# Linear attention into two gated MLPs: the first two w3 tiles multiplied in whole fp32, and the prologue's loads, turns and small steps in another order

## The chip, the cores and the metric

The kernel runs on one core of a Trainium2 chip. The metric is the device time of one execution in microseconds (us). Five engines work beside each other: TensorE (PE, matrix products into PSUM), VectorE (DVE), ScalarE (ACT), GpSimd (POOL) and SyncE (SP, which here only starts transfers). ScalarE also starts transfers, in the order of its own program. Each engine runs its program in order, and they wait for each other only by semaphores.

## The reference

```python
# r, k, v: 4 batches, 8 heads, 768 tokens, 48 dims; w, u: 8 x 48
for t in range(S):
    cur = np.einsum('bhd,bhe->bhde', u[None] * kt, vt)
    y[:, :, t] = np.einsum('bhd,bhde->bhe', rt, state + cur)
    state = w[None, :, :, None] * state + np.einsum('bhd,bhe->bhde', kt, vt)
x = y.transpose(0, 2, 1, 3).reshape(3072, 384)
h = ((x @ w1) * (x @ w2)) @ w3          # w1, w2: 384 x 1024, w3: 1024 x 1024
x = h @ w_out                           # 1024 x 384
h = x @ w_in                            # 384 x 2048
out = (h * np.cos(h)) @ w_out2          # 2048 x 384
```

## The kernel before

**The products.** Since nothing stands between w3 and w_out, the kernel multiplies these two first: w34 = w3 @ w_out, in eight tiles of 128 rows (index `ft` or `f`, 0 to 7). Nearly all products are made of a high and a low part: ScalarE rounds an fp32 tile to fp32r (the high part), VectorE or GpSimd subtracts it from the tile (the low part), and TensorE multiplies low by high, high by low and high by high into the same bank, three matmuls for one. The products of the attention itself are of plain fp32 operands.

**The stages.** After a prologue (up to the first `up_a`), eight steps of 384 tokens run the first MLP; the attention of later tokens runs between their matmuls. Then six groups of 512 tokens run the second MLP. TensorE is the engine that all of this is arranged around.

**The prologue** does two things at once.

1. Eight tiles of w34. Tile `ft` of w3 is loaded into `w3_raw` (two buffers, `start_w3`, L655), rounded on ScalarE (`w3t_high`, L660), its low part made on VectorE (`w3t_low`, L907), multiplied on TensorE with w_out's parts `wo_h`, `wo_l` (L1226, L1229, L1232, 24 matmuls), and the result is split again (`w34_high` L666, `w34_low` L912). Tile ft can be loaded once `w3t_low(ft - 2)` is done. w_out comes in four pieces of 2 x 128 rows (`start_piece`, `piece`, 0 to 3; GpSimd makes the low parts of pieces 2 and 3); pieces 4 and on are w1 and w2 in columns.
2. The attention of the first three chunks of 128 tokens, whose result is the first x. A `burst(m, n)` (L1090) makes on TensorE the scores and the sums of k v of chunk m, and the output y of chunk n. It needs for chunk m: `kT_sc`, `rT_sc` (VectorE, `scale_dims`, L833), `k_sc` (GpSimd, `scale_k`, L424), v. For y of chunk n it needs the masked scores and the states (VectorE, `take_sums`, L878), which need the decayed states (GpSimd, `decay_states`, L455) and the diagonal of the scores (GpSimd, `diagonal`, L446, from z, which VectorE sums in `sum_kur` from what GpSimd multiplied in `times_u` and `times_r`). On TensorE the bursts stand thus: `burst(0, None)` ahead of tile 2; `burst(1, 0)`, `burst(2, 1)`, `burst(None, 2)` in the middle (after t = 3) of tiles 3, 4 and 5.

**The turn of y.** x must have its features on the partitions, and the heads of y stand elsewhere. So y goes through DRAM: ScalarE copies it out of PSUM (`copy_y`, L619; `burst(.., n)` may only begin once y of chunk n - 1 is copied) and stores one half, SP stores the other half and, when both have landed, loads it back as `x_raw` (`turn_over`, L367). ScalarE and VectorE split it (`x_high`, `x_low`), and `up_a(0, 0, 0)` waits for all three chunks (L1273).

**SP's order.** SP also loads k and r in both layouts (`load_krT`, L346, and `load_kr`, L355, two transfers each) and v (`load_v`). Each buffer is double, so the loads of chunk n wait for the use of chunk n - 2. In the loop at L398 SP issues v of chunk n + 2, turns chunk n, then loads k and r of chunk n + 4.

`bursts`, `scaled_at`, `raw_at`, `k_at` and `z_at` are tables that place the later chunks in the slots of the eight steps; the change does not touch them.

## Time and profile before

| | us |
|---|---|
| median of 3 runs | 819.29 |
| lowest and highest run | 814.72, 820.82 |
| the profiled execution, its own time | 816.2 |
| its span (what the profile covers) | 814.7 |
| TensorE busy, VectorE, ScalarE, GpSimd | 796.2, 411.8, 376.1, 357.2 |
| first matmul of the first MLP (end of the prologue) | 61.06 |

The profile counts from the start of the span. A matmul's busy time overlaps the next one's, since its end is modelled: the distance from start to start is what one costs in a row of them. "PEclk" is the granted clock of TensorE as a share of 2.4 GHz. Weight loads (PEld) run beside the matmuls.

### The profile page before, as it was taken

To read this page: it belongs to the slowest core of one execution; us is meant where nothing else is said; L and a number is where in the kernel's file an instruction comes from. 1 tells how busy PE (TensorE), PEld (TensorE's weight loads), DVE (VectorE), ACT (ScalarE), POOL (GpSimd) and SP (SyncE) were. 2 spreads that over 40 slices of the span, in tenths; PEclk is the share of its full clock that TensorE was granted. 3 is DMA by queue.
4 is the path that set the end of the run, shared out by engine and by line. 5 is a ranking of instruction groups with operands and counts; after the bars stand their busy time and mean duration, and the time that the engine had idled before them with its cause. 6 is when DMAs were issued, how large, how long until landed. Compare 5 with 4: busy or idle time off the path is not lost.

```text
span 814.7 us, 16334 instructions
## 1 busy us (share of the span) xinstructions
PE 796.2 (98%) x6724; PEld 716.9 (88%) x6724; DVE 411.8 (51%) x651; ACT 376.1 (46%) x641; POOL 357.2 (44%) x315
## 2 busy tenths in 40 slices
PE   6979999999999999999999999999999999999998
PEld 5879999999999999999998888888888888888886
DVE  7872633333343434322449755555555554554643
ACT  5332322222222222222448766665665765766664
POOL 4753655456554546431124443432432432433432
PEclk9999999999999999999999999999999999999999
DMA  9882524344342425022232001001001001000001
GB/s 307 284 237 84 159 78 124 89 112 123 96 123 76 132 74 142 24 51 78 78 97 78 1 1 40 0 1 39 0 1 39 1 0 40 1 0 20 21 1 39
DMA packets 79054, 58.95 MB, mean 72 GB/s; under 512 B 23297, under 2 KB 72578, under 8 KB 78978
## 3 DMA queue, kind: packets, MB, share of 16 engines
q1 hardware_dynamic: 63554, 46.61, 19.4%
q10 hardware_dynamic: 15424, 11.28, 4.5%
q8 instruction: 53, 0.87, 0.5%
q14 instruction: 23, 0.19, 0.1%
HBM read 48.43 MB, written 9.44 MB: 71 GB/s over the span
## 4 chain that ended last, share of the span: by engine, by line
PE 92%; DVE 2%; POOL 2%; DMA 2%; issue 1%; SPq 0%; ACT 0%; ACTq 0%; POOLq 0%; DVEq 0%
PE p_h L1086 24%; PE p_acc L1086 13%; PE p_a L1086 12%; PE p_b L1086 12%; PE p_out L1300 8%; PE p_out L1301 8%; PE p_out L1304 8%; PE p_y L1105 2%; PE p_x L1100 2%; PE p_x L1096 1%; PE p_y L1111 1%; DMA y_transposed<-yT 1%; POOL ku L436 1%; DVE w3t_l L909 1%; DMA w_raw<-in_moe_w3t 0%
## 5 line engine op out<-in xcount | busy, mean ns | idle before, releaser
L601 POOL TENSOR_TENSOR g_l<-g,g_h 128x512 fp32r<-128x512 f32 x96 | 149.8, 1560 | 241.0 <-ACT g_h L771 241.0
L478 POOL TENSOR_TENSOR g_l<-g,g_h 128x384 fp32r<-128x384 f32 x64 | 72.5, 1132 | 166.8 <-ACT g_h L635 166.8
L1035 DVE TENSOR_TENSOR g<-angle,p_h 128x512 f32<-128x512 f32 x96 | 65.8, 685 | 109.2 <-ACT angle L780 109.2
L1086 PE MATMUL p_h<-y_l,wi_h 128*128 128x512 f32 x288 | 112.1, 389 | 0.0
L1086 PE MATMUL p_h<-y_h,wi_h 128*128 128x512 f32 x288 | 112.1, 389 | 0.0
L1300 PE MATMUL p_out<-g_h,wq_l 128*128 128x512 f32 x288 | 112.1, 389 | 0.0
L1086 PE MATMUL p_h<-y_h,wi_l 128*128 128x512 f32 x288 | 112.1, 389 | 0.0
L1301 PE MATMUL p_out<-g_h,wq_h 128*128 128x512 f32 x288 | 112.0, 389 | 0.0
L771 ACT CAST g_h<-g 128x512 fp32r<-128x512 f32 x96 | 59.7, 621 | 67.1 <-PE p_out L1304 42.4
L635 ACT CAST g_h<-g 128x384 fp32r<-128x384 f32 x64 | 32.9, 513 | 114.8 <-DVE g L893 114.8
L893 DVE TENSOR_TENSOR g<-a_sb,p_b 128x384 f32<-128x384 f32 x64 | 35.2, 550 | 98.2 <-PE p_b L1086 98.2
L776 ACT ACTIVATE angle<-angle 128x512 f32<-128x512 f32 x96 | 60.6, 631 | 49.6 <-DVE angle L1045 49.6
L1304 PE MATMUL p_out<-g_l,wq_h 128*128 128x512 f32 x288 | 80.9, 389 | 0.0
L631 ACT COPY a_sb<-p_a 128x384 f32<-128x384 f32 x64 | 30.7, 479 | 94.6 <-PE p_a L1086 89.2
L1045 DVE SCALAR_TENSOR_TENSOR angle<-turns,angle 128x512 f32<-128x512 int32 x96 | 71.3, 743 | 3.3
L780 ACT ACTIVATE angle<-angle,half_pi 128x512 f32<-128x512 f32 x96 | 69.5, 724 | 3.1
L1086 PE MATMUL p_a<-x_h,w_l 128*128 128x384 f32 x192 | 64.9, 338 | 4.2 <-DVE x_l L898 4.2
L1042 DVE SCALAR_TENSOR_TENSOR angle<-turns,p_h 128x512 f32<-128x512 int32 x96 | 65.4, 681 | 3.0 <-ACT turns L764 3.0
L1086 PE MATMUL p_acc<-g_h,w_l 128*128 128x384 f32 x192 | 66.5, 346 | 0.0
L1086 PE MATMUL p_a<-x_l,w_h 128*128 128x384 f32 x192 | 64.7, 337 | 0.0
L1086 PE MATMUL p_a<-x_h,w_h 128*128 128x384 f32 x192 | 64.7, 337 | 0.0
L1086 PE MATMUL p_acc<-g_h,w_h 128*128 128x384 f32 x192 | 64.3, 335 | 0.0
(104 smaller groups left out, 1719.9 us busy)
## 6 DMA issues: line engine op xcount, KB each, us to landing
kT_raw<-in_k_dims SPq DMA_DIRECT2D x24, 256.0 KB, 3.1
rT_raw<-in_r_dims SPq DMA_DIRECT2D x24, 256.0 KB, 3.4
v_raw<-in_v_tokens SPq DMA_DIRECT2D x24, 256.0 KB, 3.1
k_raw<-in_k_tokens SPq DMA_DIRECT2D x24, 192.0 KB, 2.5
r_raw<-in_r_tokens SPq DMA_DIRECT2D x24, 192.0 KB, 2.9
x_raw<-y_transposed SPq DMA_DIRECT2D x24, 192.0 KB, 2.6
out<-out_sb SPq DMA_DIRECT2D x18, 256.0 KB, 2.0
w_raw<-in_moe_w3t ACTq DMA_DIRECT2D x8, 512.0 KB, 5.0
```

The costliest lines, as they stand in the source:

```text
L478: nc.gpsimd.tensor_tensor(g1_l[:, n % 2, :], g1[:, n % 2, :], g1_h[:, n % 2, :].bitcast(F32), ALU.subtract).then_inc(s_gl, 1)
L601: nc.gpsimd.tensor_tensor(g2_l[:, par, :], g2[:, par, :], g2_h[:, par, :].bitcast(F32), ALU.subtract).then_inc(s_g2l, 1)
L771: nc.scalar.copy(g2_h[:, n % 2, :], g2[:, n % 2, :]).then_inc(s_g2h, 1)
L776: nc.scalar.activation(angle[:, n % 2, :], angle[:, n % 2, :], ACT.Abs).then_inc(s_ang, 1)
L780: nc.scalar.activation(angle[:, n % 2, :], angle[:, n % 2, :], ACT.Sin, bias=half_pi[:, :], scale=-1.0).then_inc(s_sin, 1)
L1035: nc.vector.tensor_tensor(g2[:, n % 2, :], angle[:, n % 2, :], p_h[n % 4][:, :], ALU.mult).then_inc(s_g2, 1)
L1042: nc.vector.scalar_tensor_tensor(out=angle[:, n % 2, :], in0=turns[:, n % 2, :], scalar=-TWO_PI_HI, in1=p_h[n % 4][:, :], op0=ALU.mult, op ...
L1045: nc.vector.scalar_tensor_tensor(out=angle[:, n % 2, :], in0=turns[:, n % 2, :], scalar=-TWO_PI_LO, in1=angle[:, n % 2, :], op0=ALU.mult, ...
L1086: ins = mm(dst, lhs(x), rhs(y), start=first and q == 0 and p == 0, stop=last and q == len(tiles) - 1 and p == 2)
L1300: mm(bank[t][:, :], wq_l[:, f, cols], g2_h[:, f % 2, :], start=f == 0, stop=False)
L1301: mm(bank[t][:, :], wq_h[:, f, cols], g2_h[:, f % 2, :], start=False, stop=False)
L1304: ins = mm(bank[t][:, :], wq_h[:, f, t * P:(t + 1) * P], g2_l[:, f % 2, :], start=False, stop=f == NF2 - 1)
```

## The change

The rows of the new kernel below bear its own line numbers, which are higher by 5 to 47.

- Tiles 0 and 1 of w34 are no longer split. The new `w34_whole` multiplies the loaded fp32 tile of w3 by the loaded fp32 pieces of w_out, 8 matmuls a tile, as soon as they are there. `WHOLE = 2`. The rounding, the low part and the 3 x 8 matmuls of these two tiles are gone. `w3_raw` is now free for tile 2 when tile 0 is multiplied (before: when its low part was made), and `w3t_h`, `w3t_l` are first used by tile 2.
- The pieces of w_out are still split for tiles 2 to 7; GpSimd takes pieces 0 and 1 (before: 2 and 3), VectorE 2 and 3.
- The diagonals of chunks 0, 1 and 2 are made by ScalarE: 8 activations of 128 x 64 for one GpSimd operation of 128 x 512. They have a semaphore of their own.
- GpSimd: `decay_states` is parted into `decay_second(n)` and `decay_first(n + 1)`, and `k_sc` of chunks 1 and 2 comes ahead of u and r of its chunk.
- VectorE: the table of powers comes first, without a w3 tile and pieces between; `scale_dims` is parted in two.
- TensorE: the bursts stand earlier in tiles 3, 4 and 5: after t = 1, 2 and 0 (before: after t = 3 in each).
- SP: y of chunk 0 and 1 is turned with only v between, k and r of chunk 4 are loaded ahead of the turn of chunk 2, and from chunk 5 on k and r are loaded ahead of the turn of chunk n - 2, with v.
- ScalarE: the small steps, the copies of y, x and the loads of w1 and w2 in another order.

```diff
-        sp.wait_ge(s_w3[0], 32)
+        sp.wait_ge(s_krT[0], 32)
...
-        for n in range(NCH):
+        for n in range(HC - 1):
+            load_v(n + 2)
+            turn_over(n)
+        load_krT(4)
+        load_kr(4)
+        turn_over(2)
+        load_v(4)
+        for n in range(HC, NCH):
             if n + 2 < NCH:
+                load_krT(n + 2)
+                load_kr(n + 2)
                 load_v(n + 2)
             turn_over(n)
-            if n + 4 < NCH:
-                load_krT(n + 4)
-                load_kr(n + 4)
...
         def start_w3(ft):
-            if ft >= 2:
-                act.wait_ge(s_wtl, ft - 1)
+            if ft >= 2 * WHOLE:
+                act.wait_ge(s_wtl, ft - 2 * WHOLE + 1)
+            elif ft >= WHOLE:
+                act.wait_ge(s_w34, ft - WHOLE + 1)
...
+        def diagonal(n):
+
+            act.wait_ge(s_z, n + 1)
+            if n >= 2:
+                act.wait_ge(s_y, 2 * (n - 1))
+            for h in range(H):
+                ins = nc.scalar.activation(scores[:, n % 2, h, :], ident_sub[:, :], ACT.Identity, bias=0.0,
+                                           scale=z[:, n % 2, h, :])
+            ins.then_inc(s_diag0, 1)
...
+        half_masks()
+        for i in range(NWO):
+            piece(i)
+        w34_high(0)
         start_w3(2)
...
         w3t_high(2)
         w34_high(1)
+        start_w3(3)
+        act.wait_ge(s_halves, 4)
+        diagonal(0)
+        start_w3(4)
         w3t_high(3)
+        w34_high(2)
+        start_w3(5)
         start_piece(4)
         start_piece(5)
...
+        def w34_whole(ft):
+
+            pe.wait_ge(s_w3[ft], 16)
+            for t in range(NF):
+                if t % 2 == 0:
+                    pe.wait_ge(s_st[t // 2], 16)
+                ins = mm(p_acc[ft][:, 0:DM], w3_raw[:, ft, t, :], A_SLOTS[t // 2][:, t % 2 * DM:(t % 2 + 1) * DM],
+                         start=t == 0, stop=t == NF - 1)
+            ins.then_inc(s_w34, 1)
...
-                if t == 3 and f in (3, 4, 5):
-                    burst(f - 2 if f < 5 else None, f - 3)
+                if (f, t) == (3, 1):
+                    burst(1, 0)
+                elif (f, t) == (4, 2):
+                    burst(2, 1)
+                elif (f, t) == (5, 0):
+                    burst(None, 2)
```

ScalarE's order around the copy of chunk 1's y:

```diff
+        diagonal(2)
         start_w3(6)
+        piece(4)
+        x_high(0, 0, 0)
+        copy_y(1)
         piece(5)
-        start_piece(6)
-        start_piece(7)
-        copy_y(1)
-        x_high(0, 0, 0)
```

TensorE at the start of the program, before. `p_acc0` and `p_acc1` are the banks of tiles 0 and 1; the rows after the last repeat its two in turn until both tiles are done, and then comes `burst(0, None)`.

```order
L1226 MATMUL p_acc0<-wo_h,w3t_h 128x384 x8
L1229 MATMUL p_acc0<-wo_h,w3t_l 128x384 x8
L1245 MATMUL p_a<-ident,kU_table 128x128 x4
L1226 MATMUL p_acc1<-wo_h,w3t_h 128x384 x8
L1232 MATMUL p_acc0<-wo_l,w3t_h 128x384 x8
L1229 MATMUL p_acc1<-wo_h,w3t_l 128x384
L1232 MATMUL p_acc1<-wo_l,w3t_h 128x384
```

And now, up to and with that burst (the rows that write `p_x0` and `p_x1`):

```order
L1282 MATMUL p_acc0<-stage_a,w3_raw 128x384 x6
L1282 MATMUL p_acc0<-stage_more,w3_raw 128x384 x2
L1290 MATMUL p_a<-ident,kU_table 128x128 x4
L1282 MATMUL p_acc1<-stage_a,w3_raw 128x384 x6
L1282 MATMUL p_acc1<-stage_more,w3_raw 128x384 x2
L1138 MATMUL p_x0<-rT_sc,kT_sc 64x64 x8
L1142 MATMUL p_x0<-v_raw,k_sc 64x48 x8
L1138 MATMUL p_x1<-rT_sc,kT_sc 64x64 x8
L1142 MATMUL p_x1<-v_raw,k_sc 64x48 x8
```

48 matmuls of fp32r operands have become 16 of fp32 operands, and nothing in front of them is made by ScalarE or VectorE.

SP around the turns of y of chunks 1 and 2, before: the first row is v of chunk 3, the first store is that of chunk 1, the next four loads are k and r of chunk 5, then v of chunk 4 and the turn of chunk 2.

```order
L365 DMA v_raw<-in_v_tokens 128x512
L338 DMA y_transposed<-yT 48x4x64 x2
L377 ISA
L377 DMA x_raw<-y_transposed 128x3x128
L352 DMA kT_raw<-in_k_dims 128x4x128
L352 DMA rT_raw<-in_r_dims 128x4x128
L360 DMA k_raw<-in_k_tokens 128x384
L360 DMA r_raw<-in_r_tokens 128x384
L365 DMA v_raw<-in_v_tokens 128x512
L338 DMA y_transposed<-yT 48x4x64 x2
L377 ISA
L377 DMA x_raw<-y_transposed 128x3x128
```

And now, again from v of chunk 3 on; the four loads are k and r of chunk 4:

```order
L370 DMA v_raw<-in_v_tokens 128x512
L343 DMA y_transposed<-yT 48x4x64 x2
L382 ISA
L382 DMA x_raw<-y_transposed 128x3x128
L357 DMA kT_raw<-in_k_dims 128x4x128
L357 DMA rT_raw<-in_r_dims 128x4x128
L365 DMA k_raw<-in_k_tokens 128x384
L365 DMA r_raw<-in_r_tokens 128x384
L343 DMA y_transposed<-yT 48x4x64 x2
L382 ISA
L382 DMA x_raw<-y_transposed 128x3x128
```

The four loads that stood between the turns of chunks 0 and 1 are the ones that stand here now; those of chunk 5 and v of chunk 4 have gone behind the turn of chunk 2.

GpSimd after the branch of the slow path, before: the two decays of chunk 0, then chunk 1.

```order
L460 TENSOR_TENSOR decayed1<-state1,decay 128x192
L466 TENSOR_TENSOR decayed0<-state0,decay 128x192
L436 TENSOR_TENSOR ku<-k_raw,u_table 128x384
L443 TENSOR_TENSOR kur<-ku,r_raw 128x384
L429 TENSOR_TENSOR k_sc<-k_raw,k_table 128x8x48
L451 TENSOR_TENSOR scores<-ident_sub,z 128x512
```

And now:

```order
L471 TENSOR_TENSOR decayed1<-state1,decay 128x192
L440 TENSOR_TENSOR k_sc<-k_raw,k_table 128x8x48
L479 TENSOR_TENSOR decayed0<-state0,decay 128x192
L447 TENSOR_TENSOR ku<-k_raw,u_table 128x384
L454 TENSOR_TENSOR kur<-ku,r_raw 128x384
```

`k_sc` of chunk 1 has moved ahead by three operations, and the diagonal (`scores`) has left GpSimd.

## Rows read from the trace of the kernel before

**Rows 1.** The page: busy time of each engine, share of the span, instructions.

```profile
PE 796.2 (98%) x6724; PEld 716.9 (88%) x6724; DVE 411.8 (51%) x651; ACT 376.1 (46%) x641; POOL 357.2 (44%) x315
```

**Rows 2.** The chain of waits, 41 to 62 us: start, length, what.

```profile
50.06 0.60 SPq L338
...
50.71 6.21 DMA y_transposed<-yT
...
57.08 2.71 DMA x_raw<-y_transposed
...
59.82 0.52 ACT x_h L641
...
60.36 0.57 DVE x_l L898
```

**Rows 3.** Busy time by stretch: stretch, length, engines (instructions), granted clock, DMA share, GB/s.

```profile
20.09:56.90 36.81, 34.77 (x528) 33.15 (x528) 31.05 (x41) 13.28 (x20) 27.33 (x24) 1.00 0.88 273
56.90:61.06 4.16, 0.00 (x0) 0.03 (x1) 1.92 (x4) 0.89 (x2) 0.00 (x0) 0.96 0.57 147
61.06:64.08 3.02, 3.02 (x9) 3.02 (x10) 0.33 (x1) 0.00 (x0) 0.00 (x0) 0.50 0.47 166
...
28.32:29.23 0.91, 0.17 (x1) 0.03 (x1) 0.78 (x2) 0.38 (x1) 0.91 (x2) 1.00 0.03 9
35.85:37.20 1.35, 0.17 (x1) 0.03 (x1) 1.35 (x3) 0.28 (x1) 0.70 (x1) 1.00 0.76 262
```

**Rows 4.** TensorE in order of time: start, length, line, out<-in, count, idle before.

```profile
11.02 2.44 PE L1229 MATMUL p_acc<-wo_h,w3t_l 128*128 128x384 f32 x8
13.75 0.66 PE L1245 MATMUL p_a<-ident,kU_table 128*128 128x128 f32 x4 [0.29 <-DVE kU_table L939]
...
17.58 0.34 PE L1232 MATMUL p_acc<-wo_l,w3t_h 128*128 128x384 f32 x1
17.76 0.34 PE L1229 MATMUL p_acc<-wo_h,w3t_l 128*128 128x384 f32 x1
```

**Rows 5.** TensorE, `burst(None, 2)`, in order of time.

```profile
43.90 0.68 PE L1105 MATMUL p_y<-scores,v_raw 64*64 64x64 f32 x16
44.41 0.63 PE L1111 MATMUL p_y<-rT_sc,state 64*64 64x64 f32 x16
```

**Rows 6.** ScalarE and the transfers it starts (ACTq), in order of time.

```profile
5.78 0.83 ACT L653 CAST wo_h<-stage_a 128x768 fp32r<-128x768 f32 x1
...
24.05 0.50 ACTq L658 DMA_DIRECT2D w_raw<-in_moe_w3t  x1
...
28.85 1.05 ACT L664 CAST w3t_h<-w_raw 128x1024 fp32r<-128x1024 f32 x1 [1.92 <-DMA w_raw<-in_moe_w3t]
...
31.75 0.59 ACT L623 COPY yT<-p_y 128x512 f32<-128x512 f32 x1 [1.13 <-PE p_y L1111]
...
42.39 0.51 ACT L641 CAST x_h<-x_raw 128x384 fp32r<-128x384 f32 x1 [2.08 <-DMA x_raw<-y_transposed]
```

**Rows 7.** GpSimd, chunk 1 after the decays, in order of time.

```profile
24.17 2.02 POOL L436 TENSOR_TENSOR ku<-k_raw,u_table 128x384 f32<-128x384 f32 x1
...
27.58 1.45 POOL L429 TENSOR_TENSOR k_sc<-k_raw,k_table 128x384 f32<-128x384 f32 x1
```

**Rows 8.** SP's transfers of two turns, of chunk 0 and of a later one.

```profile
32.37 0.86 SPq L338 DMA_DIRECT2D y_transposed<-yT  x2
37.44 0.43 SPq L377 DMA_DIRECT2D x_raw<-y_transposed  x1
...
119.96 0.83 SPq L338 DMA_DIRECT2D y_transposed<-yT  x2
123.13 0.42 SPq L377 DMA_DIRECT2D x_raw<-y_transposed  x1
```

**Rows 9.** VectorE, the low part of two w3 tiles, in order of time.

```profile
19.84 2.09 DVE L909 TENSOR_TENSOR w3t_l<-w_raw,w3t_h 128x1024 fp32r<-128x1024 f32 x1
...
45.08 1.22 DVE L909 TENSOR_TENSOR w3t_l<-w_raw,w3t_h 128x1024 fp32r<-128x1024 f32 x1
```

More of the change, by code:

```diff
@@ L574, in _ @@
         nc.gpsimd.memset(by_token_end[:, :], 0.0).then_inc(s_by_token, 1)
-        decay_states(0)
-        for n in range(1, 5):
-            times_u(n)
-            times_r(n)
-            scale_k(n)
-            if n in (2, 3):
-                decay_states(n - 1)
-            diagonal(n)
+        decay_second(0)
+        scale_k(1)
+        decay_first(1)
+        times_u(1)
+        times_r(1)
+        scale_k(2)
+        times_u(2)
+        times_r(2)
+        decay_second(1)
+        decay_first(2)
+        times_u(3)
+        times_r(3)
+        decay_second(2)
+        decay_first(3)
+        scale_k(3)
+        diagonal(3)
+        times_u(4)
+        times_r(4)
+        scale_k(4)
+        diagonal(4)
         low(0)
@@ L712, in _ @@
         copy_y(2)
+        x_high(0, 0, 1)
+        start_piece(6)
+        start_piece(7)
         w34_high(5)
         w3t_high(7)
-        x_high(0, 0, 1)
-        start_piece(8)
-        start_piece(9)
         piece(6)
@@ L831, in link, with scaled, scale_k_dims, scale_r_dims @@
             dve.wait_ge(s_chain, steps[0])
[L833 to L847 removed]
+        def scaled(raw, table, n, out):
+            return nc.vector.tensor_tensor(
+                out[:, n % 2, :, :].rearrange("p a (s t) -> p a s t", s=2),
+                raw[:, n % 2, :, :].rearrange("p a (s t) -> p a s t", s=2),
+                table.unsqueeze(2).broadcast_to([P, HP, 2, SUB]), ALU.mult)
+        def scale_k_dims(n):
+            dve.wait_ge(s_krT[n % 2], 32 * (n // 2 + 1))
+            if n >= 2:
+                dve.wait_ge(s_x[0], 2 * (n - 1))
+                dve.wait_ge(s_x[1], 2 * (n - 1))
+            scaled(kT_raw, powers[:, :, SUB - 1::-1], n, kT_sc).then_inc(s_kTs, 1)
+        def scale_r_dims(n):
+            dve.wait_ge(s_krT[n % 2], 32 * (n // 2 + 1))
+            if n >= 2:
+                dve.wait_ge(s_y, 2 * (n - 1))
+            scaled(rT_raw, powers[:, :, 0:SUB], n, rT_sc).then_inc(s_rTs, 1)
         def sum_kur(n):
@@ L953, in _ @@
         nc.vector.tensor_tensor(by_token[:, :], w_range[:, 2:3], w_range[:, 3:4], ALU.add).then_inc(s_checked, 1)
-        sum_kur(0)
+        piece(2)
+        piece(3)
         w34_low(0)
+        scale_k_dims(0)
+        scale_r_dims(0)
         w3t_low(2)
         w34_low(1)
+        sum_kur(0)
         take_sums(0)
+        scale_k_dims(1)
+        scale_r_dims(1)
         w3t_low(3)
-        scale_dims(1)
+        w34_low(2)
         sum_kur(1)
-        w34_low(2)
+        scale_k_dims(2)
         w3t_low(4)
-        piece(4)
         take_sums(1)
-        scale_dims(2)
+        scale_r_dims(2)
         sum_kur(2)
@@ L970, in _ @@
         w3t_low(5)
-        piece(5)
+        piece(4)
         take_sums(2)
         x_low(0, 0, 0)
+        scale_k_dims(3)
         w34_low(4)
         w3t_low(6)
-        scale_dims(3)
+        piece(5)
+        scale_r_dims(3)
+        x_low(0, 0, 1)
         sum_kur(3)
@@ L979, in _ @@
         w3t_low(7)
-        x_low(0, 0, 1)
-        scale_dims(4)
-        sum_kur(4)
+        scale_k_dims(4)
+        scale_r_dims(4)
         piece(6)
-        piece(7)
         w34_low(6)
         x_low(0, 0, 2)
+        sum_kur(4)
+        piece(7)
         w34_low(7)
@@ L1247, in _ @@
         ins.then_inc(s_tabT, 1)
[L1248 to L1260 removed]
+        w34_whole(1)
         burst(0, None)
[L1262 to L1263 removed]
+        for i in range(NWO):
+            pe.wait_ge(*low_done(i))
+        for f in range(WHOLE, NF):
+            pe.wait_ge(s_wtl, f - WHOLE + 1)
             pe.wait_ge(s_w34l, f - 1)
```

101 lines of the change are left out of this document (27 added, 74 removed).

## The prediction

> **What bounds the kernel now.** I read the page first. TensorE is busy 796.2 us of a span of 814.7 [rows 1], so only some 18 us are not its work, and a change that leaves the later matmuls alone can win only where TensorE waits or runs slowly. The table of stretches shows where that is. Between 20.09 and 56.90 us it is busy 34.77 of 36.81; then it stands idle for 4.16; then its first nine matmuls of the first MLP take 3.02 us at a granted clock of 0.50, that is 1.2 GHz, where it had 1.00 (2.4 GHz) before the idle time [rows 3]. Two shorter waits, at 28.32 and 35.85, are those for the second and third burst [rows 3].
>
> The chain of waits says what ends the prologue: not TensorE, but the turn of chunk 2's y. SP starts its store at 50.06, it lands at 56.9, the load back starts at 57.08 and takes 2.71, `x_high` 0.52, `x_low` 0.57 [rows 2], and the first `up_a` starts at 61.06. `burst(None, 2)` had begun at 43.90 [rows 5] and takes about 2.3. So the path from the end of that burst to the first `up_a` is 61.06 - 46.2 = 14.9 us long, and TensorE has 10.5 us of w34 to cover it.
>
> **The change, part by part.** I follow the new order by lengths from the rows. Two of them recur: a matmul of 384 columns costs 0.175 (17.58 to 17.76) [rows 4], a tile of 24 thus 4.2; a burst 1.9 to 2.4.
>
> *Whole tiles.* Removed are 48 matmuls, added 16 of fp32 operands. The nearest rows are the fp32 matmuls of the bursts: 16 of 64 columns in 0.51 us (43.90 to 44.41) [rows 5], 32 ns each, on a quarter of the array. If they run one after another, 384 columns cost 6 x 32 = 0.19; if four run at once, 0.77. I take 0.70, near the second, because 64 x 64 tiles in different quarters have every reason to share the array and a part of the 32 ns may be issue.
> On this the Trainium skill has a rule that speaks against the change. Its page "FP8 and Floating Point Precision", section "TensorE Precision Notes", makes a true fp32 matmul four passes through the array; four passes for the three matmuls of the split product. By it the price is 4 x 0.175 = 0.70, by the lower end of the row's bounds 0.19, which would bring the first burst some 3 us forward.
>
> The tiles start when w3's tile and w_out's first piece are loaded, about 5.8 (ScalarE's cast of that piece starts at 5.78 without a wait) [rows 6]. The clock is low then: eight matmuls from 11.02 take 2.44, 0.305 each [rows 4], near the 3.02 / 9 = 0.34 of the stretch at a granted 0.50 [rows 3]. TensorE now works sooner and without gaps, so I let it be slow until 11: four matmuls at 1.3. Then four at 0.70 to 13.8, the transposes 0.5 (0.66 with the modelled end) [rows 4] to 14.3, tile 1 to 19.9. `burst(0, None)` starts at 19.9, and before at 20.09: no gain. With 0.77 and a low clock until 13 it would be 21.9, with 0.19 about 17, held by k and r of chunk 0. VectorE and ScalarE lose 2 x 2.3 us of casts and low parts; these lie beside the products, so I cost them at nothing.
>
> *Tiles 2 and 3.* They are now loaded later, because `w3_raw` is free only when a whole tile is multiplied. A w3 load takes 4.8 (24.05 to 28.85), the cast 1.05 [rows 6], the low part 1.22 [rows 9]. Tile 2: 13.8 + 0.5 + 4.8 + 1.05 + 1.2 = 21.35, while TensorE is ready at 19.9 + 1.9 = 21.8: hidden. Tile 3: its load starts after ScalarE's `w34_high(1)`, 20.4, and the tile is ready at 27.45; TensorE has finished tile 2 at 26.0. A new wait of 1.45 us. What is queued behind it is all of TensorE, but the burst after it waits for other things anyway.
> A rule of the Trainium skill would make it longer: "GPSIMD Engine Reference", in its table of specifications, says that GpSimd shares VectorE's SBUF interface and that they contend when VectorE has two SBUF inputs. The trace agrees: the same low part took 2.09 at 19.84 beside GpSimd's work and 1.22 at 45.08 [rows 9]. By the rule the wait is 2.3.
>
> *Bursts.* GpSimd made `k_sc` of chunk 1 from 27.58 on, behind `ku` and `kur` (2.02 and 1.34) [rows 7]; now it comes ahead of them, at about 23. So the waits of 0.91 and 1.35 [rows 3], of which GpSimd and VectorE are the cause, should go, and the bursts may stand earlier. `burst(1, 0)`: 27.45 + 6 x 0.175 = 28.5 to 30.85 (before to about 31.6). `burst(2, 1)`: 18 and 9 matmuls later, 35.6 to 38.0. TensorE reaches the place of `burst(None, 2)` after 18 more, at 41.1. Late next is the copy of y of chunk 1, which now stands behind `x_high(0, 0, 0)` on ScalarE. That cast needs y of chunk 0 through DRAM: 30.85 + copy 0.6 [rows 6] + 5.1 from store to load (32.37 to 37.44) [rows 8] + 4.0 for the load + cast 0.5 + copy 0.6 = 41.6. The load is a choice: it took 2.71 [rows 2] and 4.95 (37.44 to 42.39) [rows 6, 8]. So the burst runs from 41.6 to 44.0, 2.2 earlier than before, and the remaining 69 matmuls end at 56.1 (before 56.9).
>
> *The diagonals on ScalarE.* Eight activations of 64 columns against a copy of 512 columns at 0.59 [rows 6]: between 0.6 and 8 x 0.3, I take 1.4 for each chunk. ScalarE is busy 13.28 of 36.81 us here, GpSimd 27.33 [rows 3], so this is hidden on the one and relief on the other. It can only cost where it delays w3's tile 4, which has over 2 us to spare.
>
> *The turns.* SP stores y of chunk 1 at 41.7. From store to load it took 5.1 with the DMA queues full (share 0.88) [rows 3], 7.0 with three loads ahead [rows 2], 3.2 with empty ones (119.96 to 123.13) [rows 8]. Now fewer loads lie there: I take 4.2, so 45.9. Then five starts of transfers at 0.45 (x, and k and r of chunk 4), and the store of chunk 2 goes out at 48.2, before at 50.06. With those four loads, but not v, ahead of it I take 5.1: 53.3. Load 2.7, cast, low part and start 1.3: the first `up_a` at 57.3. That is 1.2 after TensorE has ended w34, so the turn still sets the end.
>
> *The clock.* A wait of 1.35 left it at 1.00, one of 4.16 brought it to 0.50 [rows 3]. With 1.2 idle I expect it to stay, and nine matmuls cost 1.6 instead of 3.02: 1.4 us.
>
> *Later.* In the eight steps loads of k and r are issued at most one turn later or a few us sooner, against 14 us between the bursts that use them: nothing, within 0.5.
>
> **Sum.** 61.06 - 57.3 = 3.8, and 1.4 for the clock: 5.2 us. The profiled execution took 816.2, so 811.0; the median of the runs shown is 819.29, 3.1 above it, so as a median 814.1.
>
> **The rivals.**
>
> *A. The turn comes in time.* If the turns take what they do with empty queues (store to load 3.2) and the load of w3's tile 3 a microsecond less than 4.8 (an estimate, from the same emptier queues), that tile is ready a microsecond earlier, w34 ends at 55.0 and x is there before. Then `up_a` starts at 55.0: 6.1 + 1.4 = 7.5 us, 811.8. For it: with whole tiles the 512 KB of tile 2 leave the crowded first 13 us, and k and r of chunk 5 leave the turn. Against it: the queues are 0.88 full on average and nothing is loaded less often. Only with a cheap fp32 matmul as well would it pass 8.2 us.
>
> *B. The turn is as slow as it was.* Store to load 5.1 for chunk 1 and 7.0 for chunk 2: `up_a` at 60.1, four us idle, and the clock falls again. 1.0 us, 818.3. For it: four loads of 0.9 MB are still ahead of that store.
>
> *C. Slower.* ScalarE's order: `copy_y(1)` behind `x_high(0, 0, 0)` puts the turn of chunk 0 into the path of chunks 1 and 2. If its store takes 7.0 and its load 4.95, the copy is made at 44.5; store 1 leaves at 44.6, lands at 51.6, store 2 leaves at 53.9, and x is there at 53.9 + 7.0 + 4.0 = 64.9: 3.8 us slower, 823.1. It decides from the point where these delays together pass 3.8 us. For it: three transfers now follow each other with nothing between that may overtake. Against it: the loads of chunk 4 no longer stand behind the first turn.
>
> **How the numbers follow.** The forecast, 3 to 7 us saved, has 0.53, A 0.20, B 0.20, C 0.07. A measurement of this kernel can tell about 1%, 8.2 us, from no change. Of A a part, and a kernel whose clock rises early, pass it: 0.13 for faster; C passes it only with more mishap: 0.02 for slower; 0.85 for within 1%. The range: from A with an early clock (810) to B (818.3). The runs shown spread by 6 us, which keeps me from narrowing it.
>
> **What would show it.** Right: in the timeline 16 matmuls `p_acc<-stage_a,w3_raw`, 0.6 to 0.8 apart when warm; `burst(0, None)` near 20; a wait of 1 to 2 us ahead of tile 3; none for `kT_sc` or `k_sc` ahead of the next two bursts; first `up_a` near 57.3 with x as its releaser and a granted clock of 1.00 after it. Wrong: a first burst at 22 or later, `burst(None, 2)` after 43, store to load of chunk 2 over 6 us, a clock of 0.50 at the first `up_a`, or TensorE idle in the eight steps.

## The result, and the profile after

| | before | after |
|---|---|---|
| median of 13 runs | 819.64 | 816.94 |
| lowest and highest | 814.72, 820.82 | 814.28, 818.35 |
| profiled execution, span | 816.2, 814.7 | 814.86, 813.3 |
| first `up_a` | 61.06 | 60.55 |

The ratio is 0.997 (95%: 0.9956 to 0.9985): the medians differ by 2.7 us, where I had forecast 5.2. It is a real gain, about half of the forecast.

The page of the kernel after, against [rows 1]:

```profile
PE 798.5 (98%) x6708; PEld 715.5 (88%) x6708; DVE 407.3 (50%) x649; ACT 380.5 (47%) x663; POOL 352.6 (43%) x312
```

TensorE is busy 2.3 us longer although it has 16 records fewer and the kernel is faster. About 2 of these are the whole tiles' own price (16 matmuls at 0.66 us for 48 at 0.175); whether it also works more slowly somewhere, the rows must show. TensorE in order of time, after (start, length, what, idle before):

```profile
6.26 6.33 PE L1282 MATMUL p_acc<-stage_a,w_raw 128*128 128x384 f32 x12 [6.26 <-DMA stage_a<-in_moe_w_out]
12.42 1.45 PE L1282 MATMUL p_acc<-stage_more,w_raw 128*128 128x384 f32 x4
...
14.15 4.04 PE L1282 MATMUL p_acc<-stage_a,w_raw 128*128 128x384 f32 x12
18.02 1.45 PE L1282 MATMUL p_acc<-stage_more,w_raw 128*128 128x384 f32 x4
19.40 0.68 PE L1138 MATMUL p_x<-rT_sc,kT_sc 64*64 64x64 f32 x16
...
28.57 0.69 PE L1268 MATMUL p_acc<-wo_h,w3t_h 128*128 128x384 f32 x1 [2.92 <-DVE w3t_l L949]
29.06 0.52 PE L1271 MATMUL p_acc<-wo_h,w3t_l 128*128 128x384 f32 x1
29.38 0.52 PE L1274 MATMUL p_acc<-wo_l,w3t_h 128*128 128x384 f32 x1
```

Each whole matmul is two records here. The first ones of tile 0 stand twice as far apart (0.64 from record to record, later 0.33). Tile 1 is eight matmuls from 14.15 to 19.40, 0.66 each (I had 0.70), and `burst(0, None)` starts at 19.40 (19.9). Then comes the wait ahead of tile 3, 2.92 instead of 1.45. Behind it the matmuls of tile 3 stand 0.32 apart, not 0.175 [rows 4]. The stretches, with the columns of [rows 3]:

```profile
25.40:28.57 3.17, 0.25 (x2) 0.00 (x0) 3.17 (x4) 0.76 (x2) 3.09 (x3) 0.88 0.19 59
28.57:34.90 6.33, 6.33 (x135) 5.82 (x136) 4.37 (x6) 2.97 (x9) 5.52 (x5) 0.52 1.01 296
34.90:59.88 24.98, 24.88 (x306) 23.76 (x306) 17.21 (x26) 12.90 (x25) 10.83 (x10) 1.00 0.71 204
59.88:60.55 0.67, 0.00 (x1) 0.03 (x1) 0.67 (x2) 0.21 (x1) 0.00 (x0) 1.00 0.99 284
60.55:63.60 3.05, 3.05 (x18) 3.05 (x19) 1.65 (x3) 0.75 (x2) 1.69 (x1) 1.00 1.01 309
```

The fall of the clock has moved. Before, it followed 4.16 us of idle time at the end of the prologue [rows 3]; now the first `up_a` waits 0.67 and its clock is 1.00, but 28.57 to 34.90 runs at 0.52, which is TensorE's lower level (1.2 GHz) nearly throughout, after the wait of 2.92. (In windows of 0.5 us the clock is down from about 27.7, within the wait, to 34.6.)

What made that wait stands in the rows of VectorE, after (`later,p_x` are the masks):

```profile
24.06 0.78 DVE L915 COPY_PREDICATED scores<-later,p_x 128x256 f32<-128x256 int32 x2 [1.96 <-ACT scores L703]
...
24.99 0.68 DVE L871 TENSOR_TENSOR kT_sc<-kT_raw,powers 128x512 f32<-128x512 f32 x1
25.59 0.99 DVE L871 TENSOR_TENSOR rT_sc<-rT_raw,powers 128x512 f32<-128x512 f32 x1
26.51 2.01 DVE L949 TENSOR_TENSOR w3t_l<-w_raw,w3t_h 128x1024 fp32r<-128x1024 f32 x1
```

of GpSimd:

```profile
26.00 1.44 POOL L447 TENSOR_TENSOR ku<-k_raw,u_table 128x384 f32<-128x384 f32 x1
27.52 1.86 POOL L454 TENSOR_TENSOR kur<-ku,r_raw 128x384 f32<-128x384 f32 x1
```

and of ScalarE:

```profile
19.52 0.33 ACTq L685 DMA_DIRECT2D w_raw<-in_moe_w3t  x1
...
22.19 1.76 ACT L703 ACTIVATE scores<-ident_sub,z 128x64 f32<-128x64 f32 x7
...
24.65 1.05 ACT L691 CAST w3t_h<-w_raw 128x1024 fp32r<-128x1024 f32 x1 [0.69 <-DMA w_raw<-in_moe_w3t]
```

The load of tile 3 starts at 19.52, the cast at 24.65 ends at 25.70. VectorE is then still busy with the masks and the scaling of chunk 1 and begins the low part 0.8 later. It takes 2.01, near the 2.09 of [rows 9], not 1.22: it begins while GpSimd is half through `ku` and ends 1.08 after `ku` does.

From there the turns carry it to the end. The chain of waits, after:

```profile
34.93 0.60 ACT yT L647
...
35.98 2.96 DMA y_transposed<-yT
...
39.15 3.74 DMA x_raw<-y_transposed
...
43.33 0.59 ACT yT L647
...
44.34 2.46 DMA y_transposed<-yT
...
48.07 1.78 SPq L357
...
50.95 0.42 SPq L343
...
51.42 5.14 DMA y_transposed<-yT
...
56.72 2.56 DMA x_raw<-y_transposed
...
60.55 1.45 PE p_a L1128 x7
```

The turns of chunks 0 and 1 are quick (3.6 and 3.1 us from SP's start of the store to its start of the load), that of chunk 2 takes 5.8, and one of SP's starts ahead of it took 1.78 instead of 0.45.

### The profile page after: what moved, and what is told of

The parts are those of the page before. It is cut to its first block, busy times and chain, and to the rows that moved or that the text cites. A ratio compares the mean times of both kernels' runs of the same rounds, so it can differ in the third digit from the quotient of the medians.

```text
span 813.3 us, 16348 instructions
## 1 busy us (share of the span) xinstructions
PE 798.5 (98%) x6708; PEld 715.5 (88%) x6708; DVE 407.3 (50%) x649; ACT 380.5 (47%) x663; POOL 352.6 (43%) x312
## 4 chain that ended last, share of the span: by engine, by line
PE 94%; DMA 3%; DVE 1%; ACT 1%; SPq 1%; issue 0%; ACTq 0%; DVEq 0%
PE p_h L1128 24%; PE p_acc L1128 13%; PE p_a L1128 12%; PE p_b L1128 12%; PE p_out L1340 8%; PE p_out L1339 8%; PE p_out L1343 8%; PE p_y L1147 2%; PE p_x L1142 2%; PE p_x L1138 2%; DMA y_transposed<-yT 1%; PE p_acc L1282 1%; PE p_y L1153 1%; DMA x_raw<-y_transposed 1%; DMA w_raw<-in_moe_w3t 1%; DMA stage_a<-in_moe_w_out 1%
## 5 line engine op out<-in xcount | busy, mean ns | idle before, releaser
L1128 PE MATMUL p_acc<-g_l,w_h 128*128 128x384 f32 x192 | 64.4, 335 | 0.0
L1128 PE MATMUL p_b<-x_h,w_h 128*128 128x384 f32 x192 | 64.2, 334 | 0.0
```

The lines of the kernel that those rows point to most:

```text
L1128: ins = mm(dst, lhs(x), rhs(y), start=first and q == 0 and p == 0, stop=last and q == len(tiles) - 1 and p == 2)
```

## The experiments

All times are medians of 5 to 13 executions, beside executions of the kernel before on the same chip; "ratio" is to those. The experiments ran on four chips, in four groups (1 to 4, 5 to 8, 9 to 12, 13 to 16), so kernels are best compared within a group. The position of a first `up_a` is that of one profiled execution. One sum ties them together: the span minus the start of the first `up_a`. It is 752.1 to 753.0 us in fifteen of the seventeen profiles after that of before; in those of before (753.6), of kernel 6 (754.0) and of kernel 7 (754.3) the clock is low behind that matmul. So the rest of the program is a constant within 0.9 us but for that clock, and what moves is the first `up_a`.

**1. Is TensorE's idle time ahead of tile 3 the loss, or its clock?** 14 extra matmuls that nobody reads, behind tile 2.

```diff
             ins.then_inc(s_w34, 1)
+            if f == WHOLE:
+                for t in range(14):
+                    mm(p_b[:, 0:DM], wo_h[:, t % NF, 0:P], wo_h[:, t % NF, :], ...)
```

> The changed kernel with 14 extra matmuls (of w_out's parts, into a bank that nobody reads yet) behind w34's tile 2, where TensorE waits for tile 3; nothing else. They take about 2.4 of the 2.92 us of that wait. Theory 1 (the wait ahead of tile 3 cost its own length and then the clock: the 6.33 us behind it ran at a granted 0.52): the wait stays, the clock stays at 1.00, tile 3's first six matmuls and burst(1, 0) take 3.4 instead of 6.2 us, the first up_a comes about 2 to 3 us earlier (near 58), median near 814.5. Rival (the turn of chunk 2, store, landing, load, sets the end whatever TensorE does): first up_a at 60 or later, median within 1 us of 816.9.

Measured: 816.0 (before 819.55), ratio 0.996 (0.9945 to 0.9975). Clock 1.00 throughout, the wait still ends at 28.01. The first `up_a` came at 59.23, 1.04 idle, 1.3 us earlier than after. Of this 0.6 is there already at `burst(0, None)` (18.81 for 19.40), and the matmul then waited for `x_low`, which stood on VectorE behind the scaling of chunk 4 (`x_high` ended at 56.9, `x_low` began at 58.5). So here the clock was worth under 1.3 us of `up_a`. The position lies between my two cases; the median fits the rival and can't be told from the changed kernel (816.94 and, in 12, 815.48).

**2. Take the wait away.** Tile 3 is loaded early, into columns of w1 not yet in use, and its low part made while VectorE waits for the diagonals.

```diff
+            if ft == 3:
+                act.dma_start(w3_third, moe_w3t[ft]...).then_inc(s_w3[1], 16)
+                return
...
             new_state(n, 0)
+            if n == 0:
+                w3t_low(3)
```

> The changed kernel with tile 3 of w3 loaded right behind tile 2, into a place in w1's unused columns, its cast ahead of the diagonals of chunk 0 and its low part in the time in which VectorE waits for them. Theory 1: no wait ahead of tile 3 (under 0.5 us instead of 2.92), a granted clock of 1.00 through to the first up_a, which comes 4.5 to 6 us earlier (55 to 56); median 811 to 812.5. Rival (the turn sets the end): the wait goes but the first up_a moves by less than 2 us; median 815 or more.

Measured: 814.66, ratio 0.9947 (0.9929 to 0.9965). No wait ahead of tile 3, but two others. TensorE's waits in this kernel:

```profile
26.38 0.24 PE L1165 MATMUL p_y<-scores,v_raw 64*64 64x64 f32 x1 [0.85 <-issue]
35.73 0.24 PE L1165 MATMUL p_y<-scores,v_raw 64*64 64x64 f32 x1 [2.06 <-DMA v_raw<-in_v_tokens]
57.94 0.41 PE L1146 MATMUL p_a<-x_h,w_l 128*128 128x384 f32 x1 [0.62 <-DVE x_l L953]
```

The first `up_a` at 57.94 is near my 57.3 (though not at 55 to 56 as expected of this run), and 4.3 us saved by the ratio, 4.9 by the medians, is near my 5.2: with the wait that I had missed taken out, the forecast nearly holds. But the waits ahead of bursts 2 and 3, which I had declared gone, were only covered. The third burst now waits for v of chunk 2, whose load SP issues with the turn.

**3. Did ScalarE's diagonals matter?** They go back to GpSimd; the rest of the change stays.

```diff
-        act.wait_ge(s_halves, 4)
-        diagonal(0)
...
         times_r(0)
+        pool.wait_ge(s_halves, 4)
+        diagonal(0)
```

> The changed kernel with the diagonals of chunks 0, 1 and 2 back on GpSimd, one operation of 1.03 us each, the rest as it is. If ScalarE's eight activations (VectorE waited 1.96 us for them, and the low part of tile 3 stands behind) make the wait ahead of tile 3: that wait falls from 2.92 to about 1.5 to 2, the clock may stay up, first up_a 1 to 4 us earlier. If moving them was a relief for GpSimd that counts: GpSimd gets 3 us more to do and burst(1, 0) or burst(2, 1) starts to wait, first up_a at 60.5 or later, median 817 or more.

Measured: 816.53, ratio 0.9964 (0.9951 to 0.9977), wait ahead of tile 3 2.78, first `up_a` 60.58. No difference from the changed kernel, so neither expectation came about.

**4. The turn of chunk 2 first.** SP issues k and r of chunk 4 behind it, and VectorE scales them behind `x_low(2)`.

```diff
-        load_krT(4)
-        load_kr(4)
         turn_over(2)
+        load_krT(4)
+        load_kr(4)
```

> The changed kernel with the loads of k and r of chunk 4 behind the turn of chunk 2 on SP (and VectorE's scaling of chunk 4 behind its part of x). Theory 1: w34 ends at 59.9 and the first up_a at 60.55, so the turn has only 0.67 us to give: median within 1 us of 816.9. Rival (the turn sets the end): x is there 2.5 us or more earlier, and the first up_a with it: 58; median 814.5 or less.

Measured: 815.32, ratio 0.995 (0.9931 to 0.9968), between the two cases; the first `up_a` at 57.4 with no idle time, as the rival had it. Now TensorE's own work sets the end. The profiled execution (811.52) was the fastest. The wait ahead of tile 3 was 2.71, yet here the clock stayed:

```profile
24.67:27.38 2.71, 0.01 (x1) 0.00 (x0) 2.70 (x3) 1.08 (x2) 2.63 (x3) 1.00 0.22 64
27.38:34.90 7.52, 7.52 (x156) 7.16 (x157) 6.09 (x10) 3.91 (x12) 6.44 (x6) 1.00 1.04 307
```

**5. Both (2 and 4), and 8, the same with later bursts.** In 8 the second to fourth burst stand later.

```diff
-(f, t) == (3, 1)
+(f, t) == (3, 2)
...
-(f, t) == (4, 2)
+(f, t) == (4, 4)
...
-(f, t) == (5, 0)
+(f, t) == (5, 1)
```

> e2_early3 and e4_turn_first together. Theory 1 with its second half (two bounds lie close together, the row of TensorE's work and the turn of chunk 2; each alone hides the other): no wait ahead of tile 3, x there before w34 ends, first up_a at 55.5 to 56.5, median 812 to 813.5, below both parts (814.66 and 815.32). Rival (what e2 and e4 gained is one and the same, the turn that starts earlier): no better than the better of the two, 814.5.

> e5_both with the three bursts one or two thirds of w34's rows later (after t = 2, 4 and 1 of tiles 3, 4 and 5, for t = 1, 2 and 0), because in e2_early3 TensorE waited 0.85 ahead of the second burst and 2.06 for v of chunk 2 ahead of the third. If TensorE's row of work is the bound there: those waits shrink by 0.2 to 0.7 us each and the first up_a comes up to 1 us earlier than in e5_both. If the turns are: they start later by the same and the first up_a with them, up to 1 us later.

Measured: 5 gave 812.8, ratio 0.9945 (0.9926 to 0.9964), its runs mostly in two heaps near 812 and 816.4, with a wait of 2.04 for v ahead of burst 3 and a clock of 0.60 behind it; 8 gave 811.95, ratio 0.9931 (0.9906 to 0.9956), with five waits over 0.4, the longest 1.45, and the clock at 1.00. The first `up_a` stands at 58.19 and 57.87 with no idle time, not at 55.5 to 56.5.

**6 and 7. The two halves of the change by themselves.** 6 is the kernel before with the whole tiles alone, 7 the kernel before with only SP's loop as the change has it.

```diff
+        def w34_whole(ft):
+            for t in range(NF):
+                ins = mm(p_acc[ft][:, 0:DM], w3_raw[:, ft, t, :], A_SLOTS[t // 2][...], ...)
...
-        for n in range(NCH):
+        for n in range(HC - 1):
+            load_v(n + 2)
+            turn_over(n)
+        load_krT(4)
+        load_kr(4)
+        turn_over(2)
+        load_v(4)
```

The first part is kernel 6, the second kernel 7.

> The kernel before with the two whole fp32 tiles alone (their loads' waits with them), GpSimd, the turns, the diagonals and the places of the bursts as before. Theory 1: TensorE reaches the first burst at the same time (20 +- 1), tile 3 then waits for its load 2 to 3 us, and nothing gives it back: slower than before, by 0.5 to 3 us, 820 to 822.5. Rival (the whole tiles are what gained): first burst 1 us or more earlier and the kernel faster than before by 1 us or more.

> The kernel before with SP's new order of turns and loads alone. Theory 1: store and load of chunk 2 no longer stand behind three loads of chunk 5 and 4, x comes 2 to 3 us sooner, TensorE waits 1 to 2.5 us ahead of the first up_a (4.16 before) and that matmul row may keep its clock: first up_a at 58 to 59.5, median 815.5 to 817.5, as much as the whole change gave. Rival (the new order pays only with the earlier bursts): within 1 us of before.

Measured: whole tiles alone 820.24, ratio 1.0022 (1.0003 to 1.004), slower by 1.5 in the medians, 1.8 by the ratio; SP's order alone 815.98, ratio 0.9965 (0.9952 to 0.9978), as much as the whole change gave. SP in kernel 6:

```profile
53.88 1.41 SPq L339 DMA_DIRECT2D y_transposed<-yT  x2
61.05 0.42 SPq L378 DMA_DIRECT2D x_raw<-y_transposed  x1
```

With the old order the turn of chunk 2 takes 7.2 us, as before (7.0 in [rows 2]); with the new one 4.9 in kernel 7. In kernel 6 `burst(0, None)` came earlier (18.89), the wait ahead of tile 3 was 2.60, and the turn of chunk 1 took 7.8 us (4.9 before); the first `up_a` stands at 64.94. In kernel 7 it stands at 60.33 behind 2.66 idle, not at 58 to 59.5: SP started the load of chunk 2's x at 52.77, but VectorE began `x_low` only at 59.64, behind the scaling of chunk 4 and low parts of w. The clock falls behind it, with a delay:

```profile
57.67:60.33 2.66, 0.00 (x0) 0.03 (x1) 2.66 (x4) 0.48 (x1) 0.77 (x1) 1.00 0.40 136
60.33:61.50 1.17, 1.17 (x6) 1.17 (x7) 0.32 (x1) 0.00 (x0) 0.00 (x0) 0.88 0.00 0
61.50:64.50 3.00, 3.00 (x11) 3.00 (x10) 0.00 (x0) 0.48 (x1) 0.00 (x0) 0.50 0.00 0
```

**9 and 10. Everything but the whole tiles; and that with 4's order of turns.** Tiles 0 and 1 are split and multiplied as before the change.

```diff
-        w34_whole(0)
+        pe.wait_ge(s_wth, 1)
+        for t in range(NF):
...
-        for i in range(NWO):
-            piece(i)
-        w34_high(0)
+        w3t_high(0)
+        piece(0)
+        piece(1)
```

> The changed kernel with w3 tiles 0 and 1 split into high and low parts and multiplied in fp32r as before; everything else of the change stays. Theory (what gained is SyncE's new order of turns; whole fp32 tiles cost, because their 5.25 us each on TensorE push tile 3's load, cast and low part back): the load of tile 3 starts near 17 instead of 19.5, no wait of more than 0.5 us stands ahead of tile 3, the granted clock stays 1.00 from 25 to 60 us, the first up_a matmul stands at 58 to 59.5 and its wait ends with x_low(2), median 814.5 to 816.5. Rival (whole fp32 tiles are what helps, since they need no low parts on VectorE): the start of burst(0) moves back by over 1 us, the first up_a stays at 60 or later, and the median is 817 or more.

> As the kernel with tiles 0 and 1 split again, and in addition the transposed loads of k and r of chunk 4 behind the turn of chunk 2 on SyncE, and VectorE's scaling of them behind x_low(2). Theory (two bounds lie within 2 us of each other: TensorE's w3 tiles and bursts, and the turn of chunk 2; here both move): first up_a at 55.5 to 57.5, no idle time of more than 0.5 us ahead of it, median 811.5 to 813.5. Rival (the whole tiles cost nothing once the turn is early): up_a near 57.5, median no better than the 815.3 of the changed kernel with this order of turns alone.

Measured: 9 gave 815.62, ratio 0.9959 (0.9947 to 0.9972), in the range I gave; but the wait ahead of tile 3 was 2.13, not under 0.5, and the first `up_a` at 60.39. That is a miss: an early load (it starts near 15) does not take the wait away. Nor does VectorE's order alone: in kernel 6 the low part began as soon as the cast had ended and took 1.23, and the wait was 2.60, because the load took 6.4 us. 10 gave 813.29, ratio 0.9925 (0.9912 to 0.9937). Its profiled execution was its longest (815.3): `burst(0, None)` began at 21.21, the clock fell after 2.13 us of idle time, TensorE set the end and came to `up_a` at 61.21, not 55.5 to 57.5:

```profile
27.46:29.59 2.13, 0.00 (x1) 0.00 (x1) 2.13 (x3) 0.48 (x1) 2.05 (x2) 1.00 0.19 56
29.59:34.90 5.31, 5.31 (x135) 4.77 (x136) 4.34 (x6) 2.98 (x10) 5.23 (x5) 0.68 1.01 280
```

**11. Everything but SP's order. 12. The changed kernel again, with no edit.**

```diff
-        for n in range(HC - 1):
-            load_v(n + 2)
-            turn_over(n)
...
+        for n in range(NCH):
+            if n + 2 < NCH:
+                load_v(n + 2)
+            turn_over(n)
```

> The changed kernel with the loop of SyncE's loads and turns in the order that it had before; all else of the change stays. Theory (SyncE's order is all that gained): the turn of chunk 2 ends later, its x load issued near 60 to 61 instead of 56.7, first up_a at 63 or later, median 819 to 821.5, no faster than the kernel before. Rival (the tiles or the diagonals carry the gain): median stays at 816.5 to 817.5.

> The changed kernel once more, nothing changed, for a second profile of it. Theory (the wait ahead of w3 tile 3 belongs to the kernel, the clock behind it falls in some executions only): the wait is again 2.5 to 3.0 us; the granted clock from 28.5 to 35 us is either near 0.5, with the first up_a at 60.5, or 0.95 and more, and then the first up_a still stands at 60 or later, with 1.5 to 2 us of idle time ahead of it, because the turn of chunk 2 ends there anyway. Rival (the fall of the clock costs in full): with the clock up the first up_a stands at 59 or earlier. Median within 1 us of 816.9 by both.

Measured: 11 gave 821.51, ratio 1.002 (1.0002 to 1.0037), first `up_a` at 68.21 in an execution of 822.4, in which the clock was low twice, for 3.4 and 6.7 us. Without SP's order the rest costs 2.5 us in the medians, 1.6 by the ratio. 12 gave 815.48, ratio 0.9956 (0.9943 to 0.9969), beside 0.997 of the first measurement. So SP's order is worth 2.7 us by itself (7) and 6.0 us in the changed kernel (12 against 11): the parts do not add up. In 12 the wait was 3.01 and the clock fell again, later and more briefly (0.73 over 29.5 to 34.9); first `up_a` at 58.90, 0.78 idle, behind VectorE's scaling of chunk 4 and `x_low`. Neither of the two outcomes written down fits, and the median is 1.5 below that of the first measurement.

**13 and 15. VectorE's order.** The low part of tile 3 ahead of the scaling of chunk 1: 13 in the changed kernel, 15 in kernel 9 (tiles split).

```diff
+        w3t_low(3)
         scale_k_dims(1)
         scale_r_dims(1)
-        w3t_low(3)
```

> The changed kernel with VectorE's low part of w3 tile 3 ahead of its scaling of k and r of chunk 1 instead of behind it. Theory (of the wait of 2.9 to 3.0 us ahead of tile 3, VectorE's order makes about a third: it is free only 0.8 to 1.1 us after the cast of ScalarE has ended, and the rest is the late load and a low part of 2.0 us beside GpSimd): the low part starts within 0.1 us of the end of the cast, the wait is 1.7 to 2.3 us, the first up_a moves by less than 0.5 us against the changed kernel where the clock stayed up (58.9), because the turn of chunk 2 ends there; median 815 to 817. Rival (the load alone makes the wait): it stays at 2.8 or more.

> Tiles 0 and 1 split again and the low part of tile 3 ahead of the scaling, all else of the change kept. Theory (with the load early, what was left of the wait, 2.13 us, was VectorE's order alone): the low part starts at the end of the masks, near 24.8, and is done by 26.9; the wait ahead of tile 3 is under 0.8 us, while the first up_a stays at 58.5 to 60.5 with its wait ended by x_low(2), so that the median is 814.5 to 816.5. Rival: the wait stays above 1.5 us.

Measured: 13 gave 816.7, ratio 0.9974 (0.9956 to 0.9993); 15 gave 813.54, ratio 0.9933 (0.9906 to 0.996), with no wait at all ahead of tile 3. VectorE in kernel 15:

```profile
25.30 1.21 DVE L950 TENSOR_TENSOR w3t_l<-w_raw,w3t_h 128x1024 fp32r<-128x1024 f32 x1
26.43 0.99 DVE L872 TENSOR_TENSOR kT_sc<-kT_raw,powers 128x512 f32<-128x512 f32 x1
```

and GpSimd:

```profile
25.45 1.42 POOL L479 TENSOR_TENSOR decayed<-state,decay 128x192 f32<-128x192 f32 x1 [1.50 <-DVE state L913]
```

Moved by two places, the low part is not only earlier but takes 1.21 instead of 2.01. GpSimd works beside it here too; but now the low part begins first, and it is GpSimd's operation that takes 1.42, where the same one of 192 columns takes 0.51 with VectorE idle. In 13 the low part takes 1.22 too, and the wait falls to 0.69. TensorE's waits in kernel 13:

```profile
23.68 0.42 PE L1268 MATMUL p_acc<-wo_h,w3t_h 128*128 128x384 f32 x1 [2.04 <-DVE w3t_l L949]
28.79 0.44 PE L1268 MATMUL p_acc<-wo_h,w3t_h 128*128 128x384 f32 x1 [0.69 <-DVE w3t_l L949]
```

But a part of that is a wait in another place: tile 2, whose load took 6.9 us here (4.7 in the first profile), was 2.04 late, so TensorE came to tile 3 later. VectorE's order made some 1.6 of the 3.0 (0.8 of queue, 0.8 of length), more than the third that I had given it. The first `up_a` of 13 stands at 62.86, not near 58.9; that tile 2's late load takes the gain back in the whole-tile kernel is my reading of one profile. Kernel 15 was faster than its range, yet in its profile the first `up_a` stands at 60.52 behind 1.93 idle, although no wait stands ahead of tile 3 and the clock is at 1.00 throughout: the turns took 5.8, 4.6 and 6.3 us there (3.6, 3.1 and 5.8 after).

**14 and 16. The parts put together, and the comparison with 10.** 14 is kernel 10 with the low part first and the bursts of kernel 8; 16 is kernel 4 once more, with no edit.

> w3 tiles 0 and 1 split again, the transposed loads of k and r of chunk 4 behind the turn of chunk 2, the low part of tile 3 ahead of the scaling, and the second to fourth burst 3, 6 and 9 matmuls later. Theory (each wait of TensorE before 57 us is worth its length once the turn is early): no wait over 1 us ahead of tile 3 and of the bursts, first up_a at 55.5 to 57, median 810.5 to 812.5, below both 813.3 (the same with neither the low part nor the bursts moved) and 812.0 (whole tiles, an early load of tile 3, later bursts). Rival (what is left is not in these waits): median 813 or more.

> The changed kernel with the transposed loads of k and r of chunk 4 behind the turn of chunk 2 once more, on the same chip as the kernel with split tiles. Theory (whole fp32 tiles cost 1.5 to 2.5 us wherever TensorE sets the end): median 814.5 to 816. Rival (the 2.0 us between the two kernels earlier were chance): 812.5 to 814.

Measured: 14 gave 811.98, ratio 0.9915 (0.9888 to 0.9942); 16 gave 815.46, ratio 0.9959 (0.994 to 0.9977), as 4 did. The two profiles of that one kernel price the clock where TensorE sets the end. Both reach `burst(0, None)` at 18.4; tile 3 begins at 27.38 and 28.40, behind 2.71 and 3.00 idle; the clock stays in 4 and is low for 3.4 us in 16. From the start of tile 3 to the first `up_a` it is 30.0 us in 4 and 31.6 in 16 (57.40 and 59.99). The first `up_a` of 14 stands at 58.3, later than I had expected, with x already there; its waits:

```profile
28.41 0.24 PE L1150 MATMUL p_y<-scores,v_raw 64*64 64x64 f32 x1 [0.55 <-issue]
37.53 0.24 PE L1150 MATMUL p_y<-scores,v_raw 64*64 64x64 f32 x1 [1.31 <-issue]
...
54.05 0.44 PE L1271 MATMUL p_acc<-wo_h,w3t_h 128*128 128x384 f32 x1 [1.26 <-DVE w3t_l L950]
```

Whole against split tiles, each pair measured together: 815.5 to 815.6 (12, 9), where the turn of chunk 2 sets the end in 9; 816.7 to 813.5 (13, 15); and 815.5 to 812.0 (16, 14), of which a part may be the bursts and the low part. Versions 8 and 14, at 812, are faster than both kernels: by about 7 us than before, beside which they were measured, and by 3.5 to 5 than the two medians of after, which come from other chips.

## Why the prediction was wrong

**The step that failed is "Tiles 2 and 3".** I had tile 3 ready at 27.45 and a wait of 1.45; it was ready at 28.52, and the wait 2.92 and 3.01 in two profiles. I put together load, cast and low part (4.8 + 1.05 + 1.2) as if the engines stood ready. The load began 0.9 earlier than I had it (19.5 for 20.4) and took 5.1, the cast 1.05; that far tile 3 was 0.55 early. But VectorE had the masks and the scaling of chunk 1 ahead of the low part (0.8), and took 2.01 for it, not 1.22 (0.8). Together that is the 1.1; the other 0.35 of the wait is that TensorE had finished tile 2 at 25.65, not at 26.0. Both figures were at hand: the slow low part in [rows 9], the queue in the new order.

What makes the low part slow is more exact than "beside GpSimd's work". The low part took 1.21 to 1.25 wherever it began with GpSimd idle, and also where it began ahead of a GpSimd operation, which then took longer instead (in before `ku` 2.02 at 24.17 beside the low part of 24.10, against 1.01 alone; 1.42 against 0.51 in 15). Where a GpSimd operation had begun first, the low part ended about 1.08 after that operation: 20.84 and 21.93 in [rows 9], 27.44 and 28.52 here. So in these rows the one that begins second waits. The Trainium skill ("GPSIMD Engine Reference", its table of specifications) warned of such contention, and I had worked out an estimate of 2.3 by its rule and set it aside. The trace agrees that the two engines contend, and the low part's 2.01 is about what that estimate took for it; it was too little because it left out the queue.

Kernel 15 shows this cause of the wait: with the order turned and an early load the wait is nothing. It does not show that the 5.2 us come back with it, since its first `up_a` is no earlier; kernel 2, with the wait gone as well, comes to 57.94.

**"The clock" failed with it.** I asked after the clock at one place, the first `up_a`. There I was right: it stays up, worth 1.4. But at the wait of 2.92 it fell. Tile 3's first six matmuls and `burst(1, 0)` took 6.3 us where I had 3.4. The sum of the failure, in the profile: tile 3 starts 1.1 late, its six matmuls take 2.3 instead of 1.05, the burst 4.05 instead of 2.35, and the burst ends at 34.91 instead of 30.85.

**The turns** then gave back some of these 4.1 us and lost others. Chunk 0: from burst to the end of the copy of chunk 1 9.0 us instead of 10.75 (store to load 3.6, forecast 5.1). Chunk 1: 3.1 instead of 4.2. Five starts on SP: 3.9 instead of 2.3. Chunk 2: 5.8 instead of 5.1. The end is 60.55 instead of 57.3. In this profile the mechanism was right: fewer loads stand ahead, the turns of the first two chunks are quicker, and the turn of chunk 2 still sets the end. In the second profile of the same kernel (12) VectorE's queue ahead of `x_low` sets it. Kernel 7 shows that SP's order, alone, gives as much as the whole change, 2.7 us in the medians. The 7.0 us of [rows 2], from which I worked down to 5.1, stood behind five loads, not three: k and r in both layouts, and v. The same turn of chunk 0 took 3.6 to 5.9 us in the eighteen profiles, so the range of this term was wider than I gave it.

**"Whole tiles": the price was right, the balance not.** 0.66 for 384 columns, against the 0.70 that I took; the split product costs 0.53. The four passes of the Trainium skill ("FP8 and Floating Point Precision", section "TensorE Precision Notes") give an estimate of 0.70, and the trace nearly agrees. I expected neither gain nor loss. By themselves the whole tiles cost 1.5 to 1.8 us (kernel 6). That TensorE holds the w3 buffers until a tile is multiplied, and so starts tile 3's load late, made the wait of 2.60 there, with a load of 6.4 us; how much of the loss is that wait, the slow turn of chunk 1 or the clock was not parted. I called the clock low in the first microseconds; the distances say so (0.305 against 0.175), but the granted clock of those rows reads 1.00.

**"Bursts".** Their waits of 0.91 and 1.35 are not seen after, as I had said, but kernel 2 shows why: TensorE came later. As soon as the wait ahead of tile 3 is gone, there are 0.85 and 2.06. **"The diagonals"** are hidden, as forecast; eight activations took 2.0, not 1.4.

**"Later".** Each of the eight steps takes 45.22 us where it took 45.14, 0.6 together, just outside my 0.5. Both profiles of the changed kernel have 45.22, while kernels 1, 3 and 9 have 45.14 with the same steps; its cause was not tried.

**The balance of the profile**: `up_a` earlier by 0.5, the clock behind it 1.4, less 0.6, is 1.3 of 1.4 measured. The medians say 2.7. The mean granted clock of every execution is on record, and it fits the profiles: 1.000 or 0.999 where the clock never falls between 16 and 76 us (1, 4, 8, 9, 13, 14, 15), 0.998 or 0.997 where it is low once for about 3.4 us (before, 2, 3, 5, 7, 10, 12, 16), 0.996 where it is low for about 7 (after, 6) and 0.994 for 10 (11). Of 90 executions of the kernel before, 15 have 0.998 and took 816.5 on average; 74 have 0.993 to 0.996 and took 819.4. So the profile from which I forecast shows one fall of the clock, while by its lower mean the clock was down for longer in most executions of that kernel. Of the 13 of the changed kernel, 11 have 0.997 or 0.998, one has 1.000, and the profiled one 0.996. The medians thus differ by more than the profiles, in the direction of the clock. Where the clock falls a second time in the kernel before, no profile shows; in kernel 6, which has its order on SP, it falls behind a wait of 1.94 ahead of a burst, at 40.5. Besides, the kernels with whole tiles differ by 1.7 us already at `burst(0, None)` (18.08 to 19.76), since the first matmuls of tile 0 stand at the double distance for a shorter or longer time. What each adds to the medians stays open.

**The rivals.** None came about alone. B (the turns are as slow as they were) has the nearest time for `up_a`, 60.1, but for another reason: TensorE arrived only at 59.88, and the first two turns were faster. A needed TensorE at 55. C, ScalarE's order, is real but small: x of chunk 0 came at 42.89 and gated the copy of chunk 1 at 43.33, only because all before it was late.

## What to carry to other kernels

When an operand's readiness is added up from its load and its conversions, write beside each step what stands ahead of it on that engine in the new order, and take the duration that it had beside the same neighbours, begun in the same order. Where a change touches two chains that end within a microsecond of each other, test each part alone: here one part of the change (the order of the transfers) gave as much as the whole, and the part that looked like the point of it (fewer matmuls and conversions) cost time by itself. A wait that vanishes from a profile may only be standing behind a longer one.
